# Spots products with val as the stationary operand, and their result turned back

**Trace summary.** How to read it: one execution, slowest core, us unless ns; L and a number is a source line. 1 busy time by engine, 2 the same in 40 slices (tenths; PEclk the granted TensorE clock), 3 DMA queues, 4 the chain that set the end, 5 groups by cost and what they waited for, 6 DMA issues and landing times.

```text
span 671.2 us, 13066 instructions
## 1 busy us (share of the span) xinstructions
PE 648.7 (97%) x4861; PEld 543.6 (81%) x4864; DVE 459.6 (68%) x820; ACT 319.2 (48%) x504; POOL 170.6 (25%) x210
## 2 busy tenths in 40 slices
PE   4999989899999999999999999999999999999998
PEld 3778865688999998988788888888888888888886
DVE  4778867876666666798799883378889516888500
ACT  4444542466555555565455554345456424445311
POOL 7421212476677365404300012100000220000000
PEclk9999999999999999999999999999999999999999
DMA  8999964778676586712511115111111121110011
GB/s 299 410 326 342 332 235 178 225 246 294 214 237 199 166 302 241 233 40 100 215 50 63 63 35 201 47 64 63 51 45 63 48 79 46 48 64 32 0 63 63
DMA packets 32505, 101.07 MB, mean 151 GB/s; under 512 B 6012, under 2 KB 6156, under 8 KB 32336
## 3 DMA queue, kind: packets, MB, share of 16 engines
q1 hardware_dynamic: 26288, 87.12, 37.5%
q0 software_dynamic: 6176, 13.41, 5.7%
HBM read 87.11 MB, written 16.80 MB: 155 GB/s over the span
## 4 chain that ended last, share of the span: by engine, by line
PE 86%; DMA 5%; DVE 4%; issue 2%; ACT 1%; SPq 1%; POOL 1%; DVEq 0%; ACTq 0%; POOLq 0%
PE ps_c L1620 8%; PE ps_c L1621 8%; PE ps_c L1622 8%; PE ps_b L1621 5%; PE ps_b L1620 5%; PE ps_b L1622 5%; PE ps_s L1490 4%; PE ps_h L1620 4%; PE ps_h L1622 4%; PE ps_h L1621 4%; PE ps_o L1505 4%; PE ps_y L1620 3%; PE ps_y L1621 3%; PE ps_y L1622 3%; PE ps_f L1620 2%; PE ps_f L1622 2%
## 5 line engine op out<-in xcount | busy, mean ns | idle before, releaser
L1215 DVE TENSOR_TENSOR w_lo<-raw,w_hi 128x1024 fp32r<-128x1024 f32 x64 | 78.3, 1235 | 42.5 <-ACT w_hi L837 42.3
L837 ACT ACTIVATE w_hi<-raw 128x1024 fp32r<-128x1024 f32 x64 | 67.8, 1060 | 49.1 <-PE ps_y L1622 39.6
L1238 DVE TENSOR_TENSOR u_lo<-u_f,u_hi 128x1792 fp32r<-128x1792 f32 x27 | 54.7, 2027 | 45.8 <-ACT u_hi L826 45.7
L1620 PE MATMUL ps_c<-c_hi,u_lo 128*128 128x512 f32 x216 | 84.4, 391 | 1.6 <-ACT f_p L792 1.4
L1622 PE MATMUL ps_c<-c_hi,u_hi 128*128 128x512 f32 x216 | 84.2, 390 | 0.0
L1621 PE MATMUL ps_c<-c_lo,u_hi 128*128 128x512 f32 x216 | 84.2, 390 | 0.0
L1620 PE MATMUL ps_h<-x_hi,w_lo 128*128 128x256 f32 (+1 forms) x256 | 71.4, 279 | 0.7 <-DVE x_lo L1222 0.5
L1622 PE MATMUL ps_h<-x_hi,w_hi 128*128 128x256 f32 (+1 forms) x256 | 72.0, 281 | 0.0
L1621 PE MATMUL ps_h<-x_lo,w_hi 128*128 128x256 f32 (+1 forms) x256 | 72.0, 281 | 0.0
L777 POOL DMA_INDIRECT out<-f_out,order x16 | 17.6, 1100 | 207.8 <-ACT f_out L792 207.2
L792 ACT ACTIVATE f_u<-ps_c 128x512 f32<-128x512 f32 x58 | 34.6, 597 | 66.7 <-PE ps_c L1622 64.4
(11 more groups left out here) (240 smaller groups left out, 1501.6 us busy)
## 6 DMA issues: line engine op xcount, KB each, us to landing
raw<-wpack SPq DMA_DIRECT2D x64, 512.0 KB, 4.9
u_f<-wunit SPq DMA_DIRECT2D x27, 512.0 KB, 3.2
v_sb<-vW SPq DMA_DIRECT2D x32, 390.0 KB, 4.9
k_sb<-kT SPq DMA_DIRECT2D x32, 250.0 KB, 4.7
q_sb<-qT SPq DMA_DIRECT2D x16, 384.0 KB, 6.0
x_dram<-x_buf SPq DMA_DIRECT2D x4, 1536.0 KB, 10.7
f_in<-x_dram SPq DMA_DIRECT2D x1, 2048.0 KB, 8.9
out<-f_out SPq DMA_DIRECT2D x8, 256.0 KB, 2.0
```

The costliest lines, as they stand in the source:

```text
L837: act.activation(w_hi[c % RING][:, :], raw[:, c % RAW, :], ACT.Copy).then_inc(s_whi, 1)
L1215: dve.tensor_tensor(w_lo[c % RING][:, :], raw[:, c % RAW, :], w_hi[c % RING][:, :].bitcast(F32), ALU.subtract).then_inc(s_wlo, 1)
L1238: dve.tensor_tensor(u_lo[n % UBUF][:, 1:8, :], u_f[n % UBUF][:, 1:8, :], u_hi[n % 2][:, :, :].bitcast(F32), ALU.subtract).then_inc(s_ulo, 1)
L1620: pe.matmul(out_, a_lo, b_hi, start=first, stop=False, skip_group_check=goes_on)
```

**Old kernel.**

| | before |
|---|---|
| median of 3 runs | 669.58 us (669.26 to 670.47) |
| the profiled execution: its time, its span | 672.94 us, 671.2 us |
| TensorE (PE) busy | 648.7 us, 97% |
| VectorE (DVE) busy | 459.6 us, 68% |
| GpSimd (POOL) busy | 170.6 us, 25% |
| granted TensorE clock over the span | 1.00 |
| attention and routing | up to about 123 us of the span |

**Computes.**

```python
    skip_score = x @ w_skip
    do_compute = skip_score > 0
    out = x.copy()
    xc = x[do_compute]
    logits = xc @ w_gate
    e_idx = np.argmax(logits, axis=1)
    ...
    for e in range(E):
        mask = e_idx == e
        h = np.maximum(xc[mask] @ w1[e], 0.0)
        y[mask] = gate_w[mask, None] * (h @ w2[e])
    out[do_compute] = xc + y
    # then, with x = out:
    h = np.maximum(np.maximum(x @ w1, x @ w2), x @ w3)
    return (h @ w_out).astype(np.float32)
```

**Change tried.** In the spots products `val` becomes the stationary operand (76 columns) and the row one-hot moves (128 columns), so the list comes out as 76 x 128. VectorE copies it to SBUF (`by_block`), and one float product with a constant matrix `joined` (76 x 76) turns it back to 128 x 76. The same product adds the two parts, with the weights that VectorE applied before, so `idx` and `gidx` are each one copy out of PSUM. `joined` is built by GpSimd among the routing constants, by a memset and four selects.

```diff
@@ constants (GpSimd)
                 pool.memset(avg[:, :], 1.0 / P).then_inc(s_rc, 1)
+                pool.memset(joined[:, :], 0.0).then_inc(s_rc, 1)
+                pool.wait_ge(s_rc, 5)
+                for n, weight in enumerate((1.0, 1.0 / P)):
+                    pool.affine_select(out=joined[:, n * NBLK:(n + 1) * NBLK], in_=joined[:, n * NBLK:(n + 1) * NBLK],
+                                       compare_op=ALU.not_equal, fill=weight, base=0, pattern=[[-1, NBLK]],
+                                       channel_multiplier=1).then_inc(s_rc, 1)
+                pool.wait_ge(s_rc, 7)
+                for n, weight in enumerate((1.0, float(NTT))):
+                    pool.affine_select(out=joined[:, n * NBLK:(n + 1) * NBLK], in_=joined[:, n * NBLK:(n + 1) * NBLK],
+                                       compare_op=ALU.not_equal, fill=weight, base=-NBLK, pattern=[[-1, NBLK]],
+                                       channel_multiplier=1).then_inc(s_rc, 1)
@@ VectorE
             dve.wait_ge(s_slot, 1)
             at = NTT * E1 + TILES
-            step(dve.tensor_reduce(idx_f[:, :], ps_cnt[:, at:at + NIX * NBLK].rearrange("p (v n) -> p n v", v=NIX),
-                                   AX.X, ALU.add))
-            dve.tensor_copy(idx[:, 0:NBLK], idx_f[:, :]).then_inc(s_route, 1)
-
-            parts = ps_cnt[:, at:at + NIX * NBLK].rearrange("p (v n) -> p v n", v=NIX)
-            step(dve.tensor_scalar(gidx_t[:, :], parts[:, 0, :], 1.0 / P, None, ALU.mult))
-            step(dve.scalar_tensor_tensor(out=gidx_f[:, :], in0=parts[:, 1, :], scalar=float(NTT), in1=gidx_t[:, :],
-                                          op0=ALU.mult, op1=ALU.add))
-            dve.tensor_copy(gidx[:, 0:NBLK], gidx_f[:, :]).then_inc(s_gidx, 1)
+            dve.tensor_copy(by_block[:, :], ps_cnt[0:NIX * NBLK, at + NIX * NBLK:]).then_inc(s_byblk, 1)
+            dve.wait_ge(s_turned, 1)
+            dve.tensor_copy(idx[:, 0:NBLK], ps_cnt[:, at:at + NBLK]).then_inc(s_route, 1)
+            dve.tensor_copy(gidx[:, 0:NBLK], ps_cnt[:, at + NBLK:at + 2 * NBLK]).then_inc(s_gidx, 1)
@@ TensorE
-            spots = ps_cnt[:, at:at + NIX * NBLK]
-            pe.matmul(spots, avg[:, :], nowhere[:, :, :].rearrange("p v n -> p (v n)"), start=True, stop=False)
+            spots = ps_cnt[0:NIX * NBLK, at + NIX * NBLK:]
+            pe.matmul(spots, nowhere[:, :, :].rearrange("p v n -> p (v n)"), avg[:, :], start=True, stop=False)
...
-                last = pe.matmul(spots, oh_row[:, n, :, j], val[:, :, :, t].rearrange("p v n -> p (v n)"),
+                last = pe.matmul(spots, val[:, :, :, t].rearrange("p v n -> p (v n)"), oh_row[:, n, :, j],
                                  start=False, stop=(t == NTT - 1))
             last.then_inc(s_slot, 1)
+            pe.wait_ge(s_byblk, 1)
+            pe.matmul(ps_cnt[:, at:at + NIX * NBLK], by_block[:, :], joined[:, :], start=True, stop=True)\
+                .then_inc(s_turned, 1)
```

More of the change, by code:

```diff
@@ L235, in build @@
             val = sb("val", [P, NIX, NBLK, NTT], BF16)
-            idx_f = sb("idx_f", [P, NBLK])
+            by_block = sb("by_block", [NIX * NBLK, P])
+            joined = sb("joined", [NIX * NBLK, NIX * NBLK])
             nowhere = sb("nowhere", [P, NIX, NBLK], BF16)
-            gidx_t = sb("gidx_t", [P, NBLK])
-            gidx_f = sb("gidx_f", [P, NBLK])
             lsum = sb("lsum", [P, NTT])
@@ L244, in build @@
             ps_y = [ps(f"ps_y{i}", [P, DM]) for i in range(TB)]
-            ps_cnt = ps("ps_cnt", [P, NTT * E1 + TILES + NIX * NBLK])
+            ps_cnt = ps("ps_cnt", [P, NTT * E1 + TILES + NIX * NBLK + P])
             ps_rank = ps("ps_rank", [P, NTT * E1])
@@ L346, in build @@
         s_slot = sem("s_slot")
+        s_byblk = sem("s_byblk")
+        s_turned = sem("s_turned")
         s_gate = sem("s_gate")
@@ L1117, in _ @@
             dve.wait_ge(s_logc, B * GROUPS)
-            dve.wait_ge(s_rc, 15)
+            dve.wait_ge(s_rc, 20)
             lg = logits[:, :, 0:E]
@@ L1555, in keep_warm @@
                               start=True, stop=True)
-            pe.wait_ge(s_rc, 15)
+            pe.wait_ge(s_rc, 20)
             keep_warm(10)
```

**Estimate beforehand.** The prediction took the first ps_h product at 123.29 us as the bound, TensorE being nearly always busy afterwards. About -0.2 us there plus 0.3 us in attention gave +0.1 us: 669.6 us, range 668.2 to 671.0.

**Outcome.** The kernel now needs 0.6% more time.

The changed kernel takes 674.54 us (median of 22 runs) where the kernel before takes 670.64 us (22 runs); the ratio is 1.006, with a 95% interval of 1.0049 to 1.007. That is slower by about 4 us, and outside the range of the prediction (668.2 to 671.0). The ratio leaves out four of the runs before (679 us and more) and two of the changed kernel (685 us and more), in which the chip was in a slower state.

The account below looks back on a forecast made before the run.

Parts of the forecast that it names:

- The change is worth what it moves the first product of the experts: End of routing: TensorE is nearly always busy from the first ps_h product at 123.29 us, so only moving that counts.
- The 24 spots products get 1.3 us faster, since 76 columns load quicker than 128: Routing, TensorE: about 85 ns a product instead of 143; the last six end near 113.2 us instead of 114.67.
- A copy of 0.29 us and a float product of about 0.35 us come in: Ahead of the indices: both are added, the 0.27 us reduce goes; idx is ready about 0.9 us sooner.
- The time of the indices hardly matters, since other things gate the first product: Between idx and the first ps_h product: little of the 0.9 us gained should reach that product.
- the prediction's gate: VectorE's order: x_lo stands behind four u_f sums, which begin when the u_f transfer lands at 120.57 us, not the rows.
- the sum: Whole kernel: about -0.2 us plus 0.3 us of attention delay gives +0.1 us, no change to be measured.
- GpSimd's five new instructions delay attention by 0.2 to 0.5 us: Ahead of the x_buf copies at 28.09 us: about 1.3 us more GpSimd work delays xn and the ps_o products.
- An earlier gather moves the collision of the `x_nat` copy: VectorE's u_f sums beside GpSimd's x_nat: earlier rows move the collision to an earlier sum, gaining 0 to 0.3 us.

**Why the prediction was wrong.**

The main cause of the measured 4 us (ratio 1.006, 1.0049 to 1.007): in the changed kernel TensorE's granted clock is 0.50 instead of 1.00 (1.2 instead of 2.4 GHz) from about 114.1 to 121 us, and the 20 products without a use behind the turning product (19 in the trace) last 6.87 us instead of 4.50, so that they are still queued when the gathered rows are there. Two changed kernels show it. With two more such products and two register reads put ahead of TensorE's wait for the copied list, so that it is busy around the turning product, the mean clock over the runs was 0.997 instead of 0.994 and the ratio fell to 1.0019 (1.0006 to 1.0033). With the clock left to fall, but 9 of the useless products taken out, the ratio fell to 1.0032 (1.0016 to 1.0048), and the rows were turned 12.13 us behind the block one-hot instead of 15.01.

What makes the clock fall is not shown. The new order makes TensorE stand still for 0.38 and 0.81 us around the turning product, and that was taken for the reason. But in the changed kernel the clock fell between 114.1 and 114.2 us, while the last spots product was running, ahead of both gaps. With the stationary columns laid side by side it fell at 112.2 us, 3.5 us ahead of the turning product. In the kernel before with nothing but a round trip put in, whose spots products are the old ones, it fell behind the gaps, at 115.1 us. The length of the stretch differs too: 6.8 us in the changed kernel, 10.2 us with the columns side by side, 3.4 us with the round trip alone and 3.4 us with the 9 products out. So the gaps did not start the fall in the profiled execution of the changed kernel; that filling them keeps the clock up more often is what the means show.

The Trainium skill, TensorE: Matmul & The Clock Gate, section The HAM clock gate, says that the array has two clock states, and that the lower is where it goes when idle. The traces agree on the two states: products of 512 columns start 0.21 us apart in one and 0.43 us in the other. They do not bear out idleness as the only way down, since in the changed kernel TensorE had run products without a gap from 109.70 us until the clock fell.

Step by step:

- *The change is worth what it moves the first product of the experts.* Mostly right. It came 2.57 us later, counted from the block one-hot, of the measured 4 us; behind it the profiled pair differs by 0.16 us only. The rest is not in this pair. (TensorE stood still for 1.23 us instead of 0.48 from there to 160 us.)
- *The 24 spots products get 1.3 us faster, since 76 columns load quicker than 128.* Wrong, the step that failed first. They took 4.49 us instead of 3.44. The weight load was 235 ns instead of 126, although it has fewer columns: they lie 48 bytes apart. The prediction scaled a load by its columns and left out how they lie. Nor does the scaling hold where they lie side by side: single loads took 115 ns for 76 columns and 98 ns for 128. The Trainium skill, TensorE: Matmul & The Clock Gate, section LDWEIGHTS, gives a load as the number of columns over 1.2 per ns. An estimate by that page is 63 ns for 76 columns; the trace has 115 ns for 76 columns side by side and 235 ns for the strided ones, so the measurement decides against it here. Nor is the load the whole story: with the columns side by side it fell to 133 ns and the spacing of the products only from 180 to 171 ns. The other thing that the swap changed is the moving operand, 128 columns 12 bytes apart instead of 76 columns 48 bytes apart. That this sets the pace is the likeliest reading, and was not tried alone.
- *A copy of 0.29 us and a float product of about 0.35 us come in.* The copy was right (0.29). The product took 0.71 us at half clock, 0.45 us at full clock, and with its hops VectorE waited 0.80 us for it, or 0.54 us at full clock. The indices came 1.89 us later instead of 0.9 us sooner.
- *The time of the indices hardly matters, since other things gate the first product.* Right only with the clock held. With the indices 1.63 us later and TensorE kept busy, the first product came 13.95 us behind the block one-hot, as in the kernel before (13.97). That was partly luck: the first rows landed 3.6 us after their gather's issue began, and 5.1 us in the kernel before, for a reason that no run shows. In the changed kernel the prediction's gate, VectorE's sums for the last stage (`u_f`) ahead of the split `x_lo`, no longer gates: VectorE was done with them and waited 2.24 us for `x_hi`, which waited for the turned rows.
- *Unforeseen, and the step missing from the sum:* the products without a use, and TensorE's clock, were put at nothing. The prediction had no term for a stretch at half clock, in which these products take 2.37 us longer, and with all of them queued the rows are turned 15.01 us behind the block one-hot, with 9 of them out 12.13 us. Nor did it ask what TensorE does while VectorE copies, or that its two register reads, until then hidden behind the spots products, would come behind the wait.
- *GpSimd's five new instructions delay attention by 0.2 to 0.5 us.* Wrong. They came (GpSimd's constants took 6.3 us instead of 5.2), but the `ps_o` products followed the `ps_s` products of their step by the same 0.90 us at that place (28.82 against 27.92 us, and 30.28 against 29.38 before), and attention ended at 101.30 us, 1.54 us earlier than in the profiled execution of the kernel before and level with the 101.19 us of the kernel that has a round trip but none of these instructions.
- *An earlier gather moves the collision of the `x_nat` copy.* The collision was real but came in another place. VectorE's arithmetic on the second index had been two operations; without them `w_lo` starts 0.25 us ahead of the second gather's issue instead of 0.18 us behind it, the issue takes 1.87 us instead of 1.02, and `x_nat` starts at 124.92 us instead of 121.59. The Trainium skill, SBUF — State Buffer, section Who interferes with whom, has VectorE and GpSimd share a pair of ports that one of them holds alone. The times fit that, 1.02 us where `w_lo` starts behind the issue and 1.87 us where it starts ahead; that the ports are the reason is not shown by any run.

What stays open: what lowers the clock, as said above. And 0.0019, about 1.3 us, is left with TensorE kept busy. A round trip alone in the kernel before cost the same 0.0019 (1.0001 to 1.0036). The late second gather, the stalls of TensorE in the first tiles (1.04 us instead of 0.48 up to 160 us) and a clock of 0.997 instead of 0.998 over the runs may all have a part in it; none was shown to. In the one try to separate the gather, with two VectorE operations put back between the two index copies, the clock was at half for 27 us (684.83 us), and it answered nothing on this.

**What to carry to other kernels.**

Before you put a round trip between engines into a stretch that keeps TensorE's clock up, ask what TensorE does during it, and which reads of registers now stand behind the wait; fill that gap first, though here that won back two thirds of the loss and not all. Fillers that keep the clock up must end before the work they wait for, at half the clock too. Price a product by how the elements of both operands lie, not by the number of columns alone.

**What the runs showed of the hardware that was not expected.**

- A strided stationary operand is dear: 76 bf16 columns 48 bytes apart load in 235 ns, the same 76 side by side in 133 ns in the same place (115 ns for the single load ahead of them); 128 columns 12 bytes apart load in 126 ns, side by side in 98 ns (a single load).
- The granted clock can fall while TensorE is busy. It did at 114.1 us with products running since 109.70 us, and at 112.2 us with products running since 110.99 us; another execution with the same gaps ahead of 112 us kept 1.00.
- It can also stay low over work without a gap: 0.50 from about 125 to 152 us, though TensorE was busy for all of these 27 us. A standstill of 1.61 us stood 2 us ahead of it; one of 0.43 us at the same place was not followed by such a stretch. That is one trace each, so the standstill is not shown to be the reason, and executions of the kernel before reached the same length (682.7 to 685.9 us) without this edit.
- The issue of an indirect DMA on GpSimd took 1.87 to 1.90 us in the five kernels where a VectorE operation of 1.2 us started 0.22 to 0.25 us ahead of it, and 1.02 us in the three where that operation started 0.18 to 0.21 us behind it.
- Making VectorE's operand a broadcast along its innermost axis raised a bf16 one-hot of 912 columns from 0.63 to 1.11 us.
